# Attention outputs of chunks 3 to 23 by token in PSUM, turned by VectorE in 32x32 blocks

### Which function is being tuned?

```python
for t in range(S):
    cur = einsum('bhd,bhe->bhde', u[None] * kt, vt)
    y[:, :, t] = einsum('bhd,bhde->bhe', rt, state + cur)
    state = w[None, :, :, None] * state + einsum('bhd,bhe->bhde', kt, vt)
x = y.transpose(0, 2, 1, 3).reshape(B * S, H * D)
h = ((x @ w1) * (x @ w2)) @ w3 @ w_out
out = ((h @ w_in) * cos(h @ w_in)) @ w_out2
```

### Which lines change?

For chunks 3 to 23 the two operands of the output matmuls swap places: scores and `rT_sc` are the stationary ones, values and state (48 columns) are moving, and `p_y` has tokens on the partitions and 384 features along the bank. VectorE transposes each 32x32 block into `yT`, in place of ScalarE's copy. Each half is then stored by two DMAs of 32 tokens by 12 blocks (four DMAs a half for the last chunk, two before) in place of one. Chunks 0 to 2 stay as they were.

```diff
+    y_blocks = y_dram[0].rearrange("(b j) t -> j b t", j=BLOCK)   # BLOCK = 32, NBLOCK = 12
...
+    def y_turned(n):
+        return yT[:, n % HC, :, :].rearrange("p h t -> p (h t)")[:, 0:HD].rearrange("p (b i) -> p b i", i=BLOCK)
...
     def store_half(engine, n, sub):
-        engine.dma_start(y_store[:, :, tokens], yT[dims[1 - sub], n % HC, :, :]).then_inc(s_yw[sub], 16)
+        for a in range(2):
+            tokens = slice(first + a * BLOCK, first + (a + 1) * BLOCK)
...
+            for side, blocks in places:
+                rows = slice(side * HEAD + a * BLOCK, side * HEAD + (a + 1) * BLOCK)
+                engine.dma_start(y_blocks[:, blocks, tokens], y_turned(n)[rows, blocks, :]).then_inc(s_yw[sub], 16)
...
 ScalarE, slot with a burst:
-                    copy_y(bursts[slot][1])
+                    store_y(bursts[slot][1])
...
 VectorE, slot with a burst, after gate(slot + 1) and before sum_kur and take_sums:
+                if bursts.get(slot, (None, None))[1] is not None:
+                    turn_y(bursts[slot][1])
...
+        def turn_y(n):
+            dve.wait_ge(s_yw[0], 16 * stores_until(n - HC))
+            dve.wait_ge(s_yw[1], 16 * stores_until(n - HC))
+            columns = y_turned(n).rearrange("p b i -> p (b i)")
+            if n < NCH - 1:
+                dve.wait_ge(s_y, 2 * (n + 1))
+                nc.vector.transpose(columns, p_y[:, 0:HD]).then_inc(s_yev, 1)
+                return
...
             def outputs(sub, h):
-                rows = slice((1 - sub) * HEAD, (1 - sub) * HEAD + D)
-                return p_y[rows, h * SUB:(h + 1) * SUB]
+                if n < HC:
+                    return p_y[dims[1 - sub], h * SUB:(h + 1) * SUB]
+                return p_y[half[1 - sub], h * D:(h + 1) * D]
 
             def inside(sub, h):
-                return mm(outputs(sub, h), v_raw[half[sub], n % 3, h, :], scores[half[sub], n % 2, h, :],
-                          start=h == 0, stop=False, skip_group_check=True)
+                values, weights = v_raw[half[sub], n % 3, h, :], scores[half[sub], n % 2, h, :]
+                if n < HC:
+                    values, weights = weights, values
+                return mm(outputs(sub, h), weights, values, start=h == 0, stop=False, skip_group_check=True)
 
             def apply(sub, h):
-                return mm(outputs(sub, h), state[half[sub], n % 2, h, :], rT_sc[half[sub], n % 2, h, :],
-                          start=False, stop=True, skip_group_check=True)
+                values, weights = state[half[sub], n % 2, h, :], rT_sc[half[sub], n % 2, h, :]
...
```

More of the change, by code:

```diff
@@ L75, in build @@
     assert STEPS[0] == HC and FIRST_CHUNK[NSTEP] == NCH and WIDE == G
+    BLOCK = 32
+    NBLOCK = HD // BLOCK
+    assert SUB == 2 * BLOCK and NBLOCK % 2 == 0 and H % 2 == 0 and HD <= H * SUB
     SW = 768
@@ L353, in build, with stores_until @@
     FIRST_DIMS, SECOND_DIMS = dims
+    def stores_until(n):
+        if n < HC:
+            return n + 1
+        return HC + 2 * (n + 1 - HC) + (2 if n == NCH - 1 else 0)
+    def y_turned(n):
+        return yT[:, n % HC, :, :].rearrange("p h t -> p (h t)")[:, 0:HD].rearrange("p (b i) -> p b i", i=BLOCK)
     def store_half(engine, n, sub):
-        tokens = slice(n * P + sub * SUB, n * P + (sub + 1) * SUB)
-        if n < NCH - 1:
-            engine.dma_start(y_store[:, :, tokens], yT[dims[1 - sub], n % HC, :, :]).then_inc(s_yw[sub], 16)
+        first = n * P + sub * SUB
+        if n < HC:
+            engine.dma_start(y_store[:, :, first:first + SUB], yT[dims[1 - sub], n % HC, :, :]).then_inc(s_yw[sub], 16)
             return
-        for rows, heads in ((dims[1 - sub], slice(0, H // 2)), (dims[sub], slice(H // 2, H))):
-            engine.dma_start(y_store[:, heads, tokens], yT[rows, n % HC, heads, :]).then_inc(s_yw[sub], 16)
+        for a in range(2):
+            tokens = slice(first + a * BLOCK, first + (a + 1) * BLOCK)
+            if n < NCH - 1:
+                places = ((1 - sub, slice(0, NBLOCK)),)
+            else:
+                places = ((1 - sub, slice(0, NBLOCK // 2)), (sub, slice(NBLOCK // 2, NBLOCK)))
+            for side, blocks in places:
+                rows = slice(side * HEAD + a * BLOCK, side * HEAD + (a + 1) * BLOCK)
+                engine.dma_start(y_blocks[:, blocks, tokens], y_turned(n)[rows, blocks, :]).then_inc(s_yw[sub], 16)
     block = ctx.enter_context(nc.Block())
@@ L393, in turn_over @@
                 sp.wait_ge(s_xl, n - HC + 1)
-            sp.wait_ge(s_yw[0], 16 * (n + 1 + twice))
-            sp.wait_ge(s_yw[1], 16 * (n + 1 + twice))
+            sp.wait_ge(s_yw[0], 16 * stores_until(n))
+            sp.wait_ge(s_yw[1], 16 * stores_until(n))
             y_back = y_dram[bass.ds(source, 1), :, n * P:(n + 1) * P].rearrange("s (t p) n -> (s p) t n", p=P)
@@ L653, in copy_y, with store_y @@
             act.wait_ge(s_y, 2 * (n + 1))
[L654 to L664, removed]
+            nc.scalar.copy(yT[:, n % HC, :, :].rearrange("p h t -> p (h t)"), p_y[:, :]).then_inc(s_yev, 1)
+            store_y(n)
+        def store_y(n):
+            act.wait_ge(s_yev, n + 1 if n < NCH - 1 else n + 2)
             if n >= 1:
-                act.wait_ge(s_yw[1], 16 * n)
+                act.wait_ge(s_yw[1], 16 * stores_until(n - 1))
             store_half(act, n, 1)
@@ L977, in take_sums @@
                 new_state(n, 1)
+        def turn_y(n):
+            dve.wait_ge(s_yw[0], 16 * stores_until(n - HC))
+            dve.wait_ge(s_yw[1], 16 * stores_until(n - HC))
+            columns = y_turned(n).rearrange("p b i -> p (b i)")
+            if n < NCH - 1:
+                dve.wait_ge(s_y, 2 * (n + 1))
+                nc.vector.transpose(columns, p_y[:, 0:HD]).then_inc(s_yev, 1)
+                return
+            dve.wait_ge(s_y, 2 * NCH + 2)
+            for bank, part in ((p_y, slice(0, HD // 2)), (p_s, slice(HD // 2, HD))):
+                nc.vector.transpose(columns[:, part], bank[:, part]).then_inc(s_yev, 1)
         def gate(n):
@@ L1216, in outputs @@
             def outputs(sub, h):
-                rows = slice((1 - sub) * HEAD, (1 - sub) * HEAD + D)
-                return p_y[rows, h * SUB:(h + 1) * SUB]
+                if n < HC:
+                    return p_y[dims[1 - sub], h * SUB:(h + 1) * SUB]
+                return p_y[half[1 - sub], h * D:(h + 1) * D]
             def inside(sub, h):
-                return mm(outputs(sub, h), v_raw[half[sub], n % 3, h, :], scores[half[sub], n % 2, h, :],
-                          start=h == 0, stop=False, skip_group_check=True)
+                values, weights = v_raw[half[sub], n % 3, h, :], scores[half[sub], n % 2, h, :]
+                if n < HC:
+                    values, weights = weights, values
+                return mm(outputs(sub, h), weights, values, start=h == 0, stop=False, skip_group_check=True)
             def apply(sub, h):
-                return mm(outputs(sub, h), state[half[sub], n % 2, h, :], rT_sc[half[sub], n % 2, h, :],
-                          start=False, stop=True, skip_group_check=True)
+                values, weights = state[half[sub], n % 2, h, :], rT_sc[half[sub], n % 2, h, :]
+                if n < HC:
+                    values, weights = weights, values
+                return mm(outputs(sub, h), weights, values, start=False, stop=True, skip_group_check=True)
             def last_outputs():
@@ L1232, in place @@
                         return outputs(sub, h)
-                    return p_s[dims[sub], h * SUB:(h + 1) * SUB]
+                    return p_s[half[sub], h * D:(h + 1) * D]
                 for h in range(H // 2):
@@ L1237, in last_outputs @@
                         for head in (h, h + H // 2):
-                            mm(place(sub, head), v_raw[half[sub], n % 3, head, :], scores[half[sub], n % 2, head, :],
+                            mm(place(sub, head), scores[half[sub], n % 2, head, :], v_raw[half[sub], n % 3, head, :],
                                start=h == 0, stop=False, skip_group_check=True)
@@ L1242, in last_outputs @@
                         for head in (h, h + H // 2):
-                            ins = mm(place(sub, head), state[half[sub], n % 2, head, :],
-                                     rT_sc[half[sub], n % 2, head, :], start=False, stop=True, skip_group_check=True)
+                            ins = mm(place(sub, head), rT_sc[half[sub], n % 2, head, :],
+                                     state[half[sub], n % 2, head, :], start=False, stop=True, skip_group_check=True)
                             if h == H // 2 - 1:
```

### Where does the old version spend its time?

The page is one execution under the profiler, slowest core; times in us unless marked ns, Lnnn a source line. Parts: engine busy times, 40 slices in busy tenths (PEclk is TensorE's granted clock), DMA queues, the critical chain, the costliest instruction groups (busy, mean ns, idle before and its releaser), DMA issues.

```text
span 786.4 us, 15802 instructions
## 1 busy us (share of the span) xinstructions
PE 780.8 (99%) x6500; PEld 672.9 (86%) x6500; DVE 427.6 (54%) x640; ACT 377.9 (48%) x648; POOL 349.6 (44%) x278
## 2 busy tenths in 40 slices
PE   9999999999999999999999999999999999999998
PEld 6999999888998889988888888888888888888886
DVE  7998655444545433123388555545554555554553
ACT  4644222222222213224367666656665665665664
POOL 2648666555656652221134444324333342433432
PEclk9999999999999999999999999999999999999999
DMA  8775344342434321202221010000001001001001
GB/s 330 275 249 170 110 137 146 102 132 78 151 98 142 97 80 33 71 20 61 62 79 41 1 41 0 1 31 11 1 1 40 1 1 40 1 1 40 1 1 40
DMA packets 47626, 57.32 MB, mean 73 GB/s; under 512 B 21825, under 2 KB 34242, under 8 KB 47554
## 3 DMA queue, kind: packets, MB, share of 16 engines
q1 hardware_dynamic: 34914, 45.83, 17.6%
q10 hardware_dynamic: 12640, 10.49, 4.2%
HBM read 46.86 MB, written 9.44 MB: 72 GB/s over the span
## 4 chain that ended last, share of the span: by engine, by line
PE 97%; DMA 2%; DVE 1%; issue 0%; SPq 0%; ACT 0%; ACTq 0%; DVEq 0%
PE p_h L1185 25%; PE p_acc L1185 13%; PE p_a L1185 13%; PE p_b L1185 13%; PE p_out L1430 8%; PE p_out L1426 8%; PE p_out L1427 8%; PE p_s L1209 2%; PE p_y L1225 2%; PE p_y L1221 1%; PE p_acc L1349 1%; DMA w_raw<-in_moe_w3t 1%; PE p_acc L1346 1%; PE p_kv L1213 1%; PE p_acc L1343 1%; DMA stage_a<-in_moe_w_out 1%
## 5 line engine op out<-in xcount | busy, mean ns | idle before, releaser
L635 POOL TENSOR_TENSOR g_l<-g,g_h 128x512 fp32r<-128x512 f32 x96 | 150.6, 1569 | 240.9 <-ACT g_h L832 240.9
L499 POOL TENSOR_TENSOR g_l<-g,g_h 128x384 fp32r<-128x384 f32 (+1 forms) x56 | 71.0, 1268 | 132.0 <-ACT g_h L679 131.8
L1134 DVE TENSOR_TENSOR g<-angle,p_h 128x512 f32<-128x512 f32 x96 | 65.9, 686 | 109.1 <-ACT angle L841 109.1
L1185 PE MATMUL p_h<-y_h,wi_l 128*128 128x512 f32 x288 | 112.0, 389 | 0.0
L1185 PE MATMUL p_h<-y_l,wi_h 128*128 128x512 f32 x288 | 112.0, 389 | 0.0
L1185 PE MATMUL p_h<-y_h,wi_h 128*128 128x512 f32 x288 | 112.0, 389 | 0.0
L1426 PE MATMUL p_out<-g_h,wq_l 128*128 128x512 f32 x288 | 112.0, 389 | 0.0
L1427 PE MATMUL p_out<-g_h,wq_h 128*128 128x512 f32 x288 | 112.0, 389 | 0.0
L983 DVE TENSOR_TENSOR g<-g,p_b 128x384 f32<-128x384 f32 (+1 forms) x56 | 34.2, 610 | 114.1 <-PE p_b L1185 113.1
L832 ACT CAST g_h<-g 128x512 fp32r<-128x512 f32 x96 | 59.9, 624 | 66.3 <-PE p_out L1430 40.2
L674 ACT COPY g<-p_a 128x384 f32<-128x384 f32 (+1 forms) x56 | 29.6, 528 | 118.0 <-PE p_a L1185 115.4
(11 more groups left out here) (128 smaller groups left out, 1635.1 us busy)
## 6 DMA issues: line engine op xcount, KB each, us to landing
krT_raw<-in_kr_dims SPq DMA_DIRECT2D x24, 512.0 KB, 4.2
kr_raw<-in_kr_tokens SPq DMA_DIRECT2D x24, 384.0 KB, 5.0
v_raw<-in_v_tokens SPq DMA_DIRECT2D x24, 192.0 KB, 5.1
x_raw<-y_transposed SPq DMA_DIRECT2D x24, 192.0 KB, 2.5
out<-out_sb SPq DMA_DIRECT2D x17, 256.0 KB, 2.0
stage_b<-in_moe_w_in SPq DMA_DIRECT2D x8, 384.0 KB, 3.1
stage_b<-in_moe_w_out SPq DMA_DIRECT2D x8, 384.0 KB, 3.0
stage_a<-in_moe_w ACTq DMA_DIRECT2D x6, 384.0 KB, 6.1
```

Source lines behind the costliest of these rows:

```text
L499: nc.gpsimd.tensor_tensor(g1_l[:, n % 2, cols], g1[:, n % 2, cols], g1_h[:, n % 2, cols].bitcast(F32), ALU.subtract).then_inc(s_gl, 1)
L635: nc.gpsimd.tensor_tensor(g2_l[:, par, :], g2[:, par, :], g2_h[:, par, :].bitcast(F32), ALU.subtract).then_inc(s_g2l, 1)
L1134: nc.vector.tensor_tensor(g2[:, n % 2, :], angle[:, n % 2, :], p_h[n % 4][:, :], ALU.mult).then_inc(s_g2, 1)
L1185: ins = mm(dst, lhs(x), rhs(y), start=first and q == 0 and p == 0, stop=last and q == len(tiles) - 1 and p == 2)
```

### What were the times without the change?

| | us |
|---|---|
| median of 3 runs | 788.01 (787.81 to 789.42) |
| profiled execution, its own time | 787.93 |
| its span in the profile | 786.4 |
| busy: TensorE | 780.8 |
| busy: VectorE | 427.6 |
| busy: ScalarE | 377.9 |
| busy: GpSimd | 349.6 |

### Did it help?

The edit hardly moved the run time (+0.19%).

The changed kernel took 789.89 us (median of 20 runs, 789.02 to 791.07) against 788.37 us before in the same comparison. The ratio is 1.0019, with a 95% interval of 1.0012 to 1.0025: slower by about 1.5 us, where 4 us less had been forecast. One of the 20 runs of the kernel before took 1591.53 us; the ratio leaves it out.

What follows compares the result with a forecast made beforehand. TensorE was taken to bound the kernel everywhere. Twenty bursts were to give 4.2 us and the last 0.3 more, taken as 4.0 for imperfect overlap of corners: 784.0 us, range 783.0 to 787.8.

Steps and rivals of the forecast that it cites:

- 4 us less: Whole kernel: 4.2 us from twenty bursts and 0.3 us from the last, taken as 4.0 in all; chance of faster 0.77.
- TensorE bounds the kernel: Whole kernel: TensorE is busy 780.8 of 786.4 us; only shortening its stream or making it wait can move the end.
- the pace of the second half: Second half of each burst: apply sets the pace; moving 48 columns, not 64, cuts about 0.11 us a round to 0.084.
- 4.2 us less: Second halves of twenty bursts: 0.21 us less per burst from apply's shorter moving operand, 4.2 us together.
- the 0.3 us less of the last burst: Last burst, where nothing stands beside the outputs: 0.3 us saved beyond the 4.2 us of the twenty bursts.
- The first half keeps its pace: First half of each burst: no change, since the scores beside the outputs still move 64 columns.
- a side case: Second half of each burst: if loading 64 weight columns sets the pace, nothing changes; chance of same time 0.15.
- The only way to a slower kernel: 20 slots: later masks or slower stores make TensorE wait 0.3 to 0.5 us each, about 791 us; chance of slower 0.08.
- VectorE's turn: VectorE behind each burst: a 128x384 turn of 0.6 to 0.9 us delays later work about 1 us, absorbed by idle time.
- The smaller stores: Output stores: 128-byte pieces land later, harmlessly, as the data is read two or more slots afterwards, over 10 us.

### Why was the prediction wrong?

The main cause: swapping the operands made the outputs' weights 64 columns wide in place of 48, and a step with 64 columns of fp32 weights takes longer than one that moved 64 columns did. Each small fp32 matmul stands as two records in the trace, and four 64x64 corners of the array work side by side; a step is one record in each corner. The outputs' corners, which pace each burst, went from 0.056 to 0.058 us a step, so each of 20 bursts took 2.00 to 2.01 us in place of 1.93. Over all 21 bursts that is 1.58 us, beside 1.5 us measured for the kernel. With the swap alone the kernel took 790.02 us against 788.71; with everything but the swap it took 788.55.

The steps are plainest in the last burst, where all corners do the outputs. Fourteen of them lie between the two rows of each pair, before (0.78 us) and after (0.82 us), on the timeline of PE:

```profile
309.70 0.22 PE L1238 MATMUL p_y<-scores,v_raw 64*48 64x64 f32 x1
310.48 0.22 PE L1243 MATMUL p_y<-rT_sc,state 64*48 64x64 f32 x1
...
310.98 0.22 PE L1273 MATMUL p_y<-v_raw,scores 64*64 64x48 f32 x1
311.80 0.22 PE L1278 MATMUL p_y<-state,rT_sc 64*64 64x48 f32 x1
```

Point by point:

- That TensorE bounds the kernel and only its own stream can move the end was right. Between the bursts its time fell by 0.20 us in all, and behind the last one by 0.04.
- The step that failed is the pace of the second half: the apply matmuls, which bring the state into the outputs, moved 64 columns and had the pace of 64 columns, so 48 were to give 0.084 us for a matmul in place of 0.11 (two records each, 0.042 and 0.055), 4.2 us less over twenty bursts. What the runs show in its place is that a step takes the longer of two things, moving the columns and loading the next weights. Before the change the load of 48 columns was the shorter one (0.045 us a step when both were 48). The swap shortened the moving part, which had set the pace, and raised the load above the old pace: 0.058. With the moving operand cut to 32 columns, half of the old, the step stayed at 0.058; with the weights cut to 48 columns and 48 moving it fell to 0.045 and the kernel to 785.65 us. So the 4.2 us less came out as 1.55 us more, and the 0.3 us less of the last burst as 0.04 more.
- That it is the load of the weights, and not something else that grows with their columns, such as the partitions that a matmul writes, no run separates. The weight loads' own records fit it: 135 ns for 64 columns and 120 for 48.
- "The first half keeps its pace, since the scores beside it still move 64 columns" failed too. The scores did keep theirs, but the outputs beside them had not been held by them: from the burst's start to the first apply matmul it took 0.93 us before (297.03 to 297.96) and 0.97 after (298.24 to 299.21). Half of the loss of a burst lies there.
- The prediction named the weights as a side case: if loading 64 columns of them sets the pace, nothing changes. The mechanism was the true one and its size was wrong: equal widths don't take equal times. 64 stationary columns are slower than 64 moving ones by about 0.0025 us a step, and 32 steps make 0.08 us a burst.
- The only way to a slower kernel that it priced, later masks or slower stores that make TensorE wait, about 791 us, didn't happen. That 789.89 us lies near that figure is chance.
- The trace of the kernel before already showed that wider weights are slower. In the first half of a burst the scores have 64 stationary and 64 moving columns, the outputs beside them 48 and 64 (timeline of PE, kernel before):

```profile
297.12 0.23 PE L1221 MATMUL p_y<-scores,v_raw 64*48 64x64 f32 x2
...
297.14 0.23 PE L1209 MATMUL p_s<-rT_sc,kT_sc 64*64 64x64 f32 x2
...
297.61 0.23 PE L1209 MATMUL p_s<-rT_sc,kT_sc 64*64 64x64 f32 x2
297.63 0.23 PE L1221 MATMUL p_y<-scores,v_raw 64*48 64x64 f32 x2
```

  The scores make 8 steps from 297.14 to 297.61, 0.059 us each; the outputs make 9 from 297.12 to 297.63, 0.057 each (unrounded, 0.058 and 0.056). Same moving width, wider weights, slower. In the second half the key-value sums, with 48 and 48, already made a step in 0.045 us.
- VectorE's turn was estimated at 0.6 to 0.9 us and took 0.58; what follows it starts 0.58 us later, where about 1 us was expected, and the idle time behind it absorbs that (1.68 us are left of 2.22). This point held: with the turn and the smaller stores but without the swap the kernel took 788.55 us against 788.71.
- The smaller stores were expected to land later. That was wrong: they land in a median of 2.0 and 2.2 us (SyncE's and ScalarE's), where the larger ones took 2.2 and 2.4. The kernel moves 64458 packets in place of 47626, and that costs nothing here.

The Trainium skill, page "TensorE: Matmul & The Clock Gate", section "LDWEIGHTS (loading the stationary operand)", gives a load of P columns about P / 1.2 ns, whatever the number of rows: an estimate of 53 ns for 64 columns and 40 for 48. The traces agree on the slope: 0.058 less 0.045 us is 13 ns for 16 columns, as that rule of the Trainium skill gives. The measured steps are about 5 ns longer than the bare loads. The same page of the Trainium skill says in its section "Back-to-back issue gap" that the spacing of matmuls is set by both operations; the runs here agree and show which of the two it is.

The whole burst nearly follows from the steps. The outputs' corners need 32 steps, the scores' and sums' corners 16 of 0.058 and 16 of 0.045, 1.65 us together; about 0.15 us come for beginning and end (1.04 less 16 x 0.056 in the last burst). Before: 32 x 0.056 + 0.15 = 1.94 (1.93 measured). After: 32 x 0.058 + 0.15 = 2.01, as measured. With the outputs' two operands both 48 columns wide the scores' corners end last: 1.65 + 0.15 = 1.80 (1.81 measured). With weights of 56 columns both ends fall together at 1.80, and 1.84 was measured: there the sum is too short.

### What carries over to other kernels?

For small fp32 matmuls back to back, count both operands. In all six combinations of widths run here the pace was the longer of the weight load and the moving part, and equal widths were not equal times. Before swapping operands to shorten the moving one, look for a group in the same trace that already has the new stationary width and read its step, not its duration of one. And when several corners of the array run side by side, a shorter step in one pair only helps down to where the other pair ends: with the outputs at 0.045 us a step a burst still took 1.81 us.

### What did the runs show of the hardware that was not expected?

- Three steps from one kind of burst: 48 stationary columns 0.045 us, 56 columns 0.052, 64 columns 0.058, with 48 columns moving. The step grows evenly with the stationary width. From 32 to 64 moving columns beside 64 stationary ones it doesn't change (0.058).
- The duration of one record hides this. An output matmul lasted 216 ns before and 218 after, while the steps, 56 and 58 ns, made the difference.
- Some executions have one hole of 0.6 to 1.1 us between two early bursts that others lack: three of the eight traces. With the turn and the smaller stores but without the swap, the stretch from 92.46 to 103.16 us lasted 10.70 us, where its neighbours lasted 9.57; TensorE's weight loads waited for nothing that the profile shows (waits of PEld):

```profile
PEld p_acc L1215 <- issue: 1.2, 1, 1.2
```

  It explains why that execution's span is 787.7 us with bursts of 1.93 us, while the median of its kernel's runs is that of before. One such stretch lasted 10.17 us with the outputs' moving operand widened to 64 columns, and one 10.57 with their weights cut to 56, in place of 9.57. What causes the hole is open.
